# Strided values ahead of the first w_k products in the first half of a sparse-attention, channel-mix and gated-convolution kernel

### What is the reference?

```python
# attention: B, H, S, D = 4, 8, 576, 64; heads 0-3 local, heads 4-7 strided
mask_local   = (rel >= 0) & (rel < 32)
mask_strided = (rel >= 0) & (pos[None, :] % 32 == pos[:, None] % 32)
attn = softmax(where(mask, scale * q @ k.T, -1e9)); x = attn @ v   # -> (4, 576, 512)
# channel mix: d_model 512, d_ff 1024
xk = mu_k * x + (1 - mu_k) * x_prev; xr = mu_r * x + (1 - mu_r) * x_prev
k = relu(xk @ w_k); v = k * k @ w_v; x = sigmoid(xr @ w_r) * v
# gated convolution: kernel 3 over the sequence
h = relu(x @ w_in); out = (h * sigmoid(conv3(h))) @ w_out
```

### Which lines change?

In the prologue of half 0, the values of the strided block are multiplied ahead of the first w_k products, and VectorE normalizes that block ahead of its mixing. The copy of the second local block to `xT` goes from VectorE to ScalarE. The warm-up is 12 matmuls of 512 columns in place of 26 of 224, and one constant matmul stands between the two local blocks of values where six stood ahead of them. The early w_k products run by row tile, not column tile by column tile. On SyncE the load of the last strided head's v goes ahead of w_k.

```diff
-    WARM_START, WARM_COLS, WARM_SLOT = 26, 224, 4
+    WARM_START, WARM_COLS, WARM_SLOT = 12, 512, 4
@@ SyncE
+            load_v_strided(sp, 0, 0, range(HG - 1, HG), vs_head)
             for i in range(WK_IN):
                 src, raw_w, _, _ = weights1[i]
                 sp.dma_start(raw_w, src).then_inc(w1_loaded[i], 16)
-            load_v_strided(sp, 0, 0, range(HG - 1, HG), vs_head)
@@ TensorE
-            keep_warm(WARM_SLOT + WARM_SLOT // 2)
             values(0, 0)
+            keep_warm(1)
             values(0, 1)
             keep_warm(WARM_SLOT)
-            for m in range(EARLY_M):
-                plain_w_k(m, (0,))
             values(0, 2)
-            for m in range(EARLY_M):
-                plain_w_k(m, range(1, EARLY_T))
+            for t in range(EARLY_T):
+                for m in range(EARLY_M):
+                    plain_w_k(m, (t,))
@@ ScalarE
             exps(0, 2)
+
+            act.wait_ge(o_done, 2)
+            nc.scalar.copy(xT[:, 0:PAIRS, 1 + Q * SET_L:1 + HALF],
+                           ps[:, BS:BS + PAIRS, 0:Q * (TILES_L - SET_L)]).then_inc(o_copied, 1)
@@ VectorE
             copy_out(0, 0)
-            copy_out(0, 1)
+            normalize(0, 2)
             dve.wait_ge(const_copied, 1)
             mix_k(0, 0)
-            normalize(0, 2)
             mix_k(0, 1)
```

### What does the profiler show before the change?

One profiled execution on the slowest core, in us unless ns is written; L12 is line 12 of the kernel. 1 busy time (PEld: TensorE's weight loads), 2 busy tenths in 40 slices (PEclk: granted clock), 3 DMA queues, 4 the chain that ended last, 5 costly groups with the idle time before them and its releaser, 6 DMA issues.

```text
span 514.6 us, 15233 instructions
## 1 busy us (share of the span) xinstructions
PE 506.7 (98%) x6109; PEld 467.8 (91%) x6109; DVE 374.1 (73%) x895; ACT 313.7 (61%) x834; POOL 136.5 (27%) x170
## 2 busy tenths in 40 slices
PE   8899999999999999999999999999999999999997
PEld 6577999999999999999999999898998899889985
DVE  4769986775766667657575499699689918986990
ACT  3479379098197296295493484378378527855752
POOL 8029984262022361022372251600000000000000
PEclk9899999999999999999999999999999999999999
DMA  9983334354243253242213604122204020410003
GB/s 200 241 247 55 68 85 69 62 161 64 52 101 73 86 122 60 77 68 60 79 48 109 265 5 160 70 103 105 83 2 161 15 89 1 160 71 14 1 1 102
DMA packets 102171, 46.24 MB, mean 90 GB/s; under 512 B 91476, under 2 KB 91604, under 8 KB 102100
## 3 DMA queue, kind: packets, MB, share of 16 engines
q1 hardware_dynamic: 97150, 37.62, 28.4%
q0 software_dynamic: 2208, 6.98, 3.8%
q10 hardware_dynamic: 2742, 0.66, 0.8%
HBM read 32.26 MB, written 12.98 MB: 88 GB/s over the span
## 4 chain that ended last, share of the span: by engine, by line
PE 82%; DVE 10%; ACT 4%; issue 3%; DVEq 0%
PE ps L911 20%; PE ps L757 7%; PE ps L758 7%; PE ps L759 7%; PE ps L854 6%; PE ps L856 6%; PE ps L857 6%; PE ps L808 5%; PE ps L809 5%; PE ps L810 5%; PE ps L620 2%; PE ps L682 2%; ACT sm L946 2%; PE ps L743 1%; PE ps L663 1%
## 5 line engine op out<-in xcount | busy, mean ns | idle before, releaser
L550 POOL TENSOR_TENSOR k_lo<-k,k_hi 128x288 fp32r<-128x288 f32 x64 | 59.5, 938 | 118.7 <-ACT k_hi L969 118.7
L808 PE MATMUL ps<-k_hi,wb_hi 128*128 128x288 f32 x256 | 76.1, 297 | 0.0
L809 PE MATMUL ps<-k_lo,wb_hi 128*128 128x288 f32 x256 | 75.5, 295 | 0.0
L810 PE MATMUL ps<-k_hi,wb_lo 128*128 128x288 f32 x256 | 75.4, 295 | 0.0
L854 PE MATMUL ps<-x_hi,wi_hi 128*128 128x288 f32 x224 | 66.1, 295 | 1.1 <-DVE x2s L1325 1.0
L757 PE MATMUL ps<-xk_hi,wa_hi 128*128 128x288 f32 x224 | 67.0, 299 | 0.0
L856 PE MATMUL ps<-x_lo,wi_hi 128*128 128x288 f32 x224 | 66.3, 296 | 0.0
L758 PE MATMUL ps<-xk_lo,wa_hi 128*128 128x288 f32 x224 | 66.1, 295 | 0.0
L759 PE MATMUL ps<-xk_hi,wa_lo 128*128 128x288 f32 x224 | 66.0, 295 | 0.0
L911 PE MATMUL ps<-wb_hi,g_hi 128*128 128x512 f32 x144 | 56.9, 395 | 0.0
L911 PE MATMUL ps<-wb_lo,g_hi 128*128 128x512 f32 x144 | 56.9, 395 | 0.0
(11 more groups left out here) (130 smaller groups left out, 1265.7 us busy)
## 6 DMA issues: line engine op xcount, KB each, us to landing
x_raw<-x2d SPq DMA_DIRECT2D x12, 576.0 KB, 5.6
x2d<-xt POOLq DMA_DIRECT2D x8, 576.0 KB, 3.8
out_dram<-ob SPq DMA_DIRECT2D x16, 256.0 KB, 2.1
raw<-in_q_dram SPq DMA_DIRECT2D x96, 36.0 KB, 1.9
raw<-in_k_dram SPq DMA_DIRECT2D x96, 36.0 KB, 1.9
x2d<-x2s SPq DMA_DIRECT2D x4, 576.0 KB, 3.7
wk_raw<-in_moe_w_k_dram SPq DMA_DIRECT2D x4, 512.0 KB, 7.7
wv_raw<-in_moe_w_v_dram SPq DMA_DIRECT2D x4, 512.0 KB, 6.2
```

Source lines behind the costliest of these rows:

```text
L550: nc.gpsimd.tensor_tensor(k2_lo[:, m], k2[:, m % K2RING], k2_hi[:, m].bitcast(F32), ALU.subtract).then_inc(k2_done, 1)
L808: nc.tensor.matmul(dst, wb_hi[:, f, cols], k2_hi[:, f, :], start=(f == 0), stop=False)
L809: nc.tensor.matmul(dst, wb_hi[:, f, cols], k2_lo[:, f, :], start=False, stop=False)
L810: mm = nc.tensor.matmul(dst, wb_lo[:, f, cols], k2_hi[:, f, :], start=False, stop=(f == FT - 1))
```

### How long did it take before?

| quantity | before |
|---|---|
| median of 3 runs | 517.0 us |
| time of the profiled execution | 516.37 us |
| its span | 514.6 us |
| PE busy | 506.7 us (98%) |
| PE weight loads busy | 467.8 us (91%) |
| VectorE busy | 374.1 us (73%) |
| ScalarE busy | 313.7 us (61%) |
| GpSimd busy | 136.5 us (27%) |

### What did the forecast say?

TensorE, busy for 98% of the span, was taken to bound the kernel. Filling the hole (0.7 to 1.1 us) and a shorter warm-up (0 to 0.4 us) sum to 0.7 to 1.5 us: forecast 515.8 us, range 513.7 to 518.0 us.

### What happened to the run time?

The kernel now needs 1.3% more time.

The changed kernel takes 524.12 us (median of six runs, 521.22 to 530.71) against 516.88 us before (six runs). The ratio is 1.0127, with a 95% interval of 1.009 to 1.0164: it is slower, by about 6.5 us by the ratio and 7.2 us by the medians. A second set of six executions gave 523.11 us beside 516.3 us, ratio 1.0126 (1.0096 to 1.0156).

A forecast was written before the change was run, and what follows sets the result against it.

The forecast's parts named there:

- The step that failed first: Warm-up at the start: more columns (6,144 against 5,824) but fewer instructions; if it ends sooner, 0 to 0.4 us gained.
- The step that failed next: TensorE before the first w_k products: 1.09 us of strided values fill the hole before the first mixed tile, gaining 0.7 to 1.1 us.
- Should still land in time: Loads of w_k, issued some 2 us later, should still land in time for a product at 20 us.
- Nothing later gives it back: After the prologue, the 0.7 to 1.5 us gain stays, since VectorE's chain behind it is released by TensorE.
- The counter-argument, the clock: Low clock lasts through strided values and eight w_k records, doubling 3.3 us: about 519.5 us; slower by over 0.5%: chance 0.09.
- normalization ended about when foreseen: VectorE normalizes the strided block from near 17.5 us, needing about 1.6 us, hence to 19.1 us.
- the first mixed tile came in time: First mix on VectorE ends near 20.2 us, about as before, because the 0.43 us copy went to idle ScalarE.
- the strided values could start near 20 us: Strided values on TensorE start near 19.1 to 19.6 us and end at 20.3 to 20.7 us.

The follow-up runs named there:

- the second profile of the changed kernel: Profile of the unmodified changed kernel in a more usual execution, 521.66 us, the fastest of its set.
- the first profile: Profile of the unmodified changed kernel in the slowest execution of its first set, 530.71 us.
- the new order alone: Kernel before with only the new TensorE order of values and products, VectorE's normalization and mixing order, and the ScalarE copy: 519.27 us, ratio 1.0038.

### Why was the prediction wrong?

The forecast was 515.8 us, with 518.0 us as the upper end; the kernel took 524.1 us, 1.27% more than before by the ratio of the two.

**The main cause.** The change alters how many instructions TensorE has, and so where the ends of its 16 KB program blocks fall in the work. A block ends about every 126 matmul records, and in no stall did the record behind its end start less than 1.2 us behind the end of the transfer that brings the next block. Where the transfer is late and the work is a run of small matmuls (18 to 64 columns), TensorE stands for 0.3 to 3.0 us. The shorter warm-up of 12 matmuls in place of 26, put alone into the kernel before, cost 0.71%; with the 14 missing records made up by narrower constants where TensorE idles it cost nothing (ratio 0.9988). In the changed kernel, 19 constant matmuls in the idle stretch ahead of the local values took the ratio from 1.0127 to 1.0062, and 19 small ones behind the strided values, which leave the prologue as changed, took it to 1.0077.

The most visible such stall is 2.35 us near 203 us, in code that the diff does not touch, in a run of 176 small matmuls that ran before without a break. The block end at record 3387 (TensorE's matmuls counted from its first) falls inside that run in both kernels, 134 records into it before and 153 in the changed kernel. What differs is when its transfer starts: about one block sooner, and at 27 columns 126 records pass in 1.2 us, less than the transfer (0.9 to 1.5 us) and the 1.2 us behind it take. If TensorE's previous block end is 27 records inside the run and not 8, the transfer starts inside the run too. The seventeen profiles, by how many matmuls the kernel has fewer than the one before:

```
fewer          transfer starts, us from     stall at
matmuls        the start of the run         record 3387, us
0  (9)         -1.3 to -0.7                 none (once 0.25)
5  (1)         -1.0                         0.31
13, 14 (3)      0.2 to  0.3                 0.92 to 1.36
19 (4)          1.1 to  1.8                 1.83 to 2.38
```

The granted clock then fell: it was 0.61 of full speed on average in 204 to 208 us. Set beside the kernel before at the same matmul, counted from the last, the second profile of the changed kernel is 0.6 us behind at 29 us, 0.7 at 200 us, 3.3 behind this stall, 4.7 when the low clock has ended, and 5.3 at the end. So in that execution 2.6 us are this stall, 1.5 us the low clock behind it, and only 0.6 us come from the prologue. The prologue varies: the first profile was 4.3 us behind at 29 us, and the kernel with the 19 small constants behind the strided values 4.1 us at 36 us, and with no stall near 203 us it stayed so, 4.4 us behind at the end.

**The step that failed first** was that the warm-up has fewer instructions and so can only end sooner, worth 0 to 0.4 us. It did end 0.3 us sooner. Fewer instructions were counted as time saved and not as a shift of everything behind them. Together with the five constants left out further on, this is about half of the loss.

**The step that failed next** was to move 1.09 us of strided values into a hole at the duration that they had behind eight long products. Being ahead of the products does not lengthen them: with the new order alone they took 1.08 us there. But with the block end at record 347 inside them and its transfer not there yet, they took 2.5 us from first to last in the second profile of the changed kernel (19.94 to 22.48 us) and 3.6 us in the first. Behind the products TensorE comes to that record later, when the transfer has arrived. With the count made up and the products put first again, the ratio went from 1.0062 to 1.0030: this is about a quarter of the loss. The parts do not simply add: with the products put first and the count left as changed, nothing was gained (1.0126), although record 347 no longer stalled.

**"Should still land in time"** was right for the w_k data and blind to the other traffic on the same DMA engines. With v loaded ahead of w_k and nothing else changed, the kernel took 1.0024 times before. With the new order of work added and the count of before, the transfer of the program block came at 20.0 us, where with the load order of before it came at 17.7 us, and TensorE stood 3.0 us for it. The remaining quarter of the loss is that load order and VectorE's new order, which made TensorE wait 1.7 us for its first mixed tile once the products were first again. These two were not told apart further.

**"Nothing later gives it back"** was wrong by itself. With the load order alone, TensorE was 0.9 us ahead at 52 us. Then VectorE stood 2.3 us, until 56.2 us, for k rows of the next batch that landed only then, and TensorE waited 0.8 us for a ReLU at 84 us; by 100 us it was 0.6 us behind. With the shorter warm-up and its count made up, a lead of 1.2 us at 29 us went the same way. Gains in the first 25 us are absorbed there.

**The counter-argument, the clock, happened and was not the main cause.** It named the low clock lasting through the strided values, with 519.5 us. The clock was at 0.50 from about 15 to 20 us in both profiles of the changed kernel, and part of that was there before (0.58 in 16 to 18 us). But with the six constants put back the kernel still took 1.0131 times before, and with the shorter warm-up alone the clock was at 1.00 from 14 to 24 us and 0.71% was lost. With 31 constants at the start the low clock lasted from 15 to 22 us, with 19 in the idle stretch it was full until 22 us, and the two took 1.0059 and 1.0062 times before. In the second case the clock fell only after the stall. How much of the typical 6.5 us is low clock is known for single executions only, as above.

**What was right:** the start ended sooner, normalization ended about when foreseen (VectorE's transpose ended at 18.5 and 18.7 us, foreseen for 19.1), the first mixed tile came in time with the copy on ScalarE (19.8 and 19.9 us, foreseen for 20.2), and the strided values could start near 20 us. They started 0.3 us or more later than foreseen, because the four constants ahead of them took 1.89 us at the low clock in place of 1.60.

### What carries over to other kernels?

When a kernel's matmul count changes, look for idle time with the releaser "issue" at the same record numbers, counted from the engine's first; if it is a grid, the edit moves the grid through the whole kernel, and a few constants in idle time move it back. Judge an edit to the prologue with the instruction count held fixed, or the measurement mixes two effects. A run of small matmuls longer than one block is where to look first. Read a short group's duration together with where the block ends fall in it, and where they will fall when it moves.

### What did the runs show of the hardware that was not expected?

- The block grid: one 16 KB transfer for about every 126 matmul records, 48 in all, with stalls of 0.3 to 3.0 us where it meets small matmuls. All kernels profiled with 5 to 19 matmuls fewer than before stalled at record 3387, between 202 and 212 us, by 0.31 to 2.38 us; of the nine with the count of before, one did, by 0.25 us.
- In the prologue, while data loads fill the DMA engines, the transfer starts 1.6 to 4.1 us behind the record at the previous block end in the six kernels that load w_k ahead of v, and 3.6 to 6.9 us behind it in the eleven that load v first. Near 200 us, with the DMA share at 0.3 to 0.5, it started 1.3 us ahead of that record before, and about 1 us behind it in the changed kernel.
- A late start of the small matmuls can hide the stall: with 31 constants at the start, and with the new order alone, they began when the transfer had landed, and ran through.
- Not tried: whether long matmuls also hide the block ends because of the depth of TensorE's queue. The Trainium skill, "TensorE: Matmul & The Clock Gate", table at its head, gives that depth as 64. No run here measures it; that record 347 did not stall behind the eight product records follows already from the times, 23.26 us against a transfer that ended at 21.82 us.
